# Attention, bilinear and PReLU layers in one kernel: the loops over token tiles written out on every engine

## The chip, the cores and the metric

One core of one Trainium2 chip. The metric is the device time of one execution in microseconds (us); lower is better. Before the change the median of three runs is 1547.98 us (1547.87 to 1548.39).

## The reference

Three layers follow one another on 4608 tokens of 512 values. Attention works in chunks of 64 tokens, and its heads are concatenated to `x`:

```
scores = q_c @ k_c.T / sqrt(64)                  # 8 heads of 64, per chunk of 64 tokens
attn   = exp(scores - max) / (sum + 1e-9)
x      = attn @ v_c                              # 4608 x 512
y      = ((x @ w1) * (x @ w2)) @ w3 @ w_out      # w1, w2: 512 x 1024; w3: 1024 x 1024; w_out: 1024 x 512
h      = y @ w_in                                # 512 x 2048
out    = (max(h, 0) + alpha * min(h, 0)) @ w_o   # w_o: 2048 x 512
```

Everything is float32.

## The kernel before

The kernel is written engine by engine, each with its own list of instructions and explicit waits on semaphores. No scheduler stands between: each engine works its list in order, and a wait holds everything behind it on that engine.

A dense product keeps its float32 accuracy by three matmuls (`product`, L274 to L280): each operand is split into a high half (a rounded copy, by ScalarE) and a low half (the rest, a subtraction by VectorE, L576), and high x high, low x high and high x low are summed in one bank of PSUM.

Tokens are worked in nine groups (GROUPS) of 512. The work has three stages.

- Opening, before about 66 us: w3 @ w_out is formed once (`w3o`) from 64 products, beside the attention of group 0. All values and waits in it are constants.
- Phase A, for each of the nine groups `t`: for each of eight slices `f` of 128 hidden columns, `dense` computes a and b (L276, L277 and L280 with `x` and `wab`), ScalarE copies a, VectorE multiplies it by b, both split the result, and `contract` multiplies it by `w3o` one slice later. Beside that runs the attention of group t+1, in four pairs of heads: `scores` (L291), `transpose_probs` (L304), `attend` (L316). At the end ScalarE copies `y_out` and stores it to `y_dram` (L528, L530).
- Phase B, for each of the nine groups: `hidden` (16 slices, `y_hl` with `wio`), PReLU on VectorE, split, `output` two slices later (`wio` with `g_hl`), then ScalarE copies and stores four tiles of `out`.

The buffers of a group alternate, so a loop over groups does two groups in one pass. The loops are hardware loops (`Fori`): the engine runs one stored body several times, its loop variable is a register, and the waits and addresses in the body that depend on it are worked out from registers. On TensorE the loops cover groups 0 to 7 in four passes, (0, 1), (2, 3), (4, 5) and (6, 7), in phase A and again in phase B; group 8 stands behind each loop, written out. On ScalarE and VectorE group 0 is written out (it also prepares weights), the loop has three passes, (1, 2), (3, 4) and (5, 6), and groups 7 and 8 are written out. SyncE loads the stages of q, k and v in a loop (`load_pair`, for groups 2 to 8) and y in another (`load_y`, 2 to 8). GpSimd builds the block-diagonal k in a loop (`build`, groups 1 to 8).

What an engine's body does before it reaches its own next group is only to wait on semaphores; no engine waits for all others at the end of a pass.

Of the kernel before, what the change touches and what calls it, by code (L numbers as in the profile page):

```python
# [35 lines left out]
def attention_bilinear_prelu(  # L36
# [10 lines left out]
    GROUPS, PAIRS, _, _, TOK = qkv.shape  # L47
# [18 lines left out]
    def slot(r):  # L66
        return r % RAW_SLOTS if r < B0 else r % 2
# [4 lines left out]
    def last_in_slot(r):  # L72
        return max((i for i in range(r) if slot(i) == slot(r)), default=None)
# [9 lines left out]
    with ExitStack() as ctx:  # L83
# [102 lines left out]
        @block.sync  # L186
        def _(sp):
            def load_pair(g, hp):
                s = hp % STAGES
                n = PAIRS * g + hp  # L190
                if not (isinstance(n, int) and n < STAGES):

                    sp.wait_ge(heads_ready, n - STAGES + 1)
                    sp.sem_inc(sp_turn, 1)
                sp.dma_start(stage[s][:, :, :], qkv[g, hp]).then_inc(stage_loaded[s], 16)

            def load_raw(r, src, cols):
                before = last_in_slot(r)
                if before is not None:
                    sp.wait_ge(w_hi_ready, before + 1)  # L200
                    sp.wait_ge(w_lo_ready, before + 1)
                sp.dma_start(raw[slot(r)][:, 0:cols], src).then_inc(raw_loaded[slot(r)], 16)  # L202

            def load_y(g):
                if isinstance(g, int):
                    sp.wait_ge(y_stored, 16 * (g + 2))
                if not (isinstance(g, int) and g == 0):
                    sp.wait_ge(y_lo_ready, NY * g)
                    sp.sem_inc(sp_turn, 1)
                sp.dma_start(y_in[:, :, :], y_dram[g]).then_inc(y_loaded, 16)  # L210

            for f in range(FA):
                load_raw(C1 + f, w3t_wo[f], W)
                if f % 2:
                    load_pair(0, f // 2)
                if f == 0:
                    sp.dma_start(alpha_sb[:, :], alpha).then_inc(alpha_loaded, 16)
            for f in range(FA):
                load_raw(C2 + f, w3t_rest[f], TOK)
            for f in range(FA):  # L220
                load_raw(A0 + f, w_ab[f].rearrange("p a k c -> p (a k c)"), W)
                if f % 2:
                    load_pair(1, f // 2)
            with sp.Fori(1, GROUPS - 1) as t:
                for hp in range(PAIRS):
                    load_pair(t + 1, hp)

            sp.wait_ge(heads_ready, PAIRS * GROUPS)
            load_y(0)
            for f in range(FB):  # L230
                load_raw(B0 + f, w_in_out[f], W)
                if f == 4:
                    load_y(1)
            sp.wait_ge(y_stored, 16 * (GROUPS + 1))
            with sp.Fori(2, GROUPS) as t:
                load_y(t)


        @block.gpsimd
        def _(pool):  # L240
            for i in range(2):
                nc.gpsimd.memset(k_bd[i][:, :, :], 0.0).then_inc(diag_zeroed, 1)
            nc.gpsimd.memset(probs_t[:, :, :, :], 0.0).then_inc(probs_t_zeroed, 1)
            nc.gpsimd.memset(ident[:, :], 0.0).then_inc(ident_zeroed, 1)
            pool.wait_ge(ident_zeroed, 1)
            nc.gpsimd.affine_select(out=ident[:, :], in_=ident[:, :], compare_op=ALU.not_equal, fill=1.0,
                                    base=0, pattern=[[-1, P]], channel_multiplier=1).then_inc(ident_ready, 1)
            pool.wait_ge(diag_zeroed, 2)
            pool.wait_ge(ident_ready, 1)

            def build(g, hp):
                s = hp % 2
                n = PAIRS * g + hp
                pool.wait_ge(stage_loaded[hp], 16 * (g + 1))
                if not (isinstance(n, int) and n < 2):
                    pool.wait_ge(scores_ready, n - 1)
                pool.sem_inc(pool_turn, 1)
                for h in range(2):
                    part = slice(D * h, D * h + D)
                    nc.gpsimd.tensor_copy(  # L260
                        k_bd[s][part, :, part],
                        stage[hp][part, 1, :].rearrange("p (c k) -> p c k", k=D),
                    ).then_inc(diag_built, 1)

            for hp in range(PAIRS):
                build(0, hp)
            with pool.Fori(0, GROUPS - 1) as t:
                for hp in range(PAIRS):
                    build(t + 1, hp)

# [2 lines left out]
        def _(pe):  # L273
# [108 lines left out]
                        contract(f - 1)  # L382
                contract(FA - 1)

            with pe.Fori(0, GROUPS - 1, 2) as t:
                phase_a(t, 0, True)
                phase_a(t + 1, 1, True)
            phase_a(GROUPS - 1, 0, False)

            def phase_b(t, par):  # L390
                def hidden(f):
                    pe.wait_ge(w_hi_ready, B0 + f + 1)
                    pe.wait_ge(w_lo_ready, B0 + f + 1)
                    pe.wait_ge(g_ready, FB * t + f + 1)
                    for k in range(NY):
                        mm = product(bank[4 + f % 4][:, :], lambda e: wio[f][:, e, P * k:P * k + P],
                                     lambda e: y_hl[par][:, e, k, :], k == 0, k == NY - 1)
                    mm.then_inc(h_ready, 1)

                def output(f):  # L400
                    pe.wait_ge(g_hi_ready, FB * t + f + 1)
                    pe.wait_ge(g_lo_ready, FB * t + f + 1)
                    if f == 0:
                        pe.wait_ge(y_free, NY * GROUPS + NY)
                    for i in range(TS):
                        if f == 0:
                            pe.wait_ge(out_copied, TS * t + i + 1)
                        mm = product(bank[i][:, :], lambda e: g_hl[f % 4][:, e, P * i:P * i + P],
                                     lambda e: wio[f][:, e, TOK:W], f == 0, f == FB - 1)
                        if f == FB - 1:  # L410
                            mm.then_inc(out_ready, 1)

                pe.wait_ge(y_hi_ready, NY * t + NY)
                pe.wait_ge(y_lo_ready, NY * t + NY)
                for f in range(FB):
                    hidden(f)
                    if f >= 2:
                        output(f - 2)
                output(FB - 2)
                output(FB - 1)  # L420

            with pe.Fori(0, GROUPS - 1, 2) as t:
                phase_b(t, 0)
                phase_b(t + 1, 1)
            phase_b(GROUPS - 1, 0)
# [17 lines left out]
        def _(act):  # L443
# [91 lines left out]
                    nc.scalar.copy(y_hl[par][:, HI, n, :], y_in[:, n, :]).then_inc(y_hi_ready, 1)  # L535

            phase_a(0, 0, first=True)
            with act.Fori(1, GROUPS - 2, 2) as t:
                phase_a(t, 1)
                phase_a(t + 1, 0)  # L540
            phase_a(GROUPS - 2, 1)
# [2 lines left out]
            def phase_b(t, par, first=False, last=False):  # L544
                for f in range(FB):
                    act.wait_ge(g_ready, FB * t + f + 5)
                    nc.scalar.copy(g_hl[f % 4][:, HI, :], g_sb[f % 2][:, :]).then_inc(g_hi_ready, 1)  # L547
                    if first and 1 <= f <= FB - B_EARLY:
                        split_hi(B0 + f + B_EARLY - 1)
                    if not last and f == FB - 4:  # L550
                        y_hi(t + 1, 1 - par)
                if first:
                    act.wait_ge(y_stored, 16 * (GROUPS + 1))
                act.wait_ge(out_stored, 16 * TS * (t + 1))
                for i in range(TS):
                    act.wait_ge(out_ready, TS * t + i + 1)
                    nc.scalar.copy(o_sb[:, i, :], bank[i][:, :]).then_inc(out_copied, 1)  # L557
                    act.wait_ge(out_copied, TS * t + TS + i + 1)
                    act.dma_start(out[bass.ds(TOK * t + P * i, P), :], o_sb[:, i, :]).then_inc(out_stored, 16)

            phase_b(0, 0, first=True)
            with act.Fori(1, GROUPS - 2, 2) as t:
                phase_b(t, 1)
                phase_b(t + 1, 0)
            phase_b(GROUPS - 2, 1)
# [5 lines left out]
        def _(dve):  # L571
# [87 lines left out]
                        split_lo(B0 + f - 3)  # L659

            phase_a(0, 0, first=True)
            with dve.Fori(1, GROUPS - 2, 2) as t:
                phase_a(t, 1)
                phase_a(t + 1, 0)
            phase_a(GROUPS - 2, 1)
# [24 lines left out]

            dve.wait_ge(alpha_loaded, 16)
            phase_b(0, 0, first=True)
            with dve.Fori(1, GROUPS - 2, 2) as t:
                phase_b(t, 1)
                phase_b(t + 1, 0)
            phase_b(GROUPS - 2, 1)
# [47 lines left out]
```

## Time and profile before

| | |
|---|---|
| median of three runs | 1547.98 us |
| the profiled execution | 1547.35 us |
| its span, first to last instruction | 1545.5 us |
| mean granted clock of TensorE | 0.996 |
| instructions in the profile | 18721 |
| DMA, mean over the span | 49 GB/s |
| instruction queues | q8: 51 packets, 0.84 MB; q14: 11 packets, 0.09 MB |

PE is TensorE's matmuls, PEld its weight loads, DVE is VectorE, ACT is ScalarE, POOL is GpSimd and SP is SyncE. Matmuls overlap: one takes longer (0.39 us for 512 columns) than the step from one to the next, so the starts in the timeline are what to read. A row of the timeline has start, duration, engine, line, operation, out<-in and, in brackets, idle time ahead of it and what ended it; "issue" there means that nothing in the profile ended it. The granted clock (PEclk) is a share of 2.4 GHz: 1.00 is that level, and 0.50 the level of 1.2 GHz. A queue's row has packets, megabytes and the share of the DMA engines' time.

### The profile page before, as it was taken

The numbers are of one execution on the slowest core, as the hardware profiler recorded it, in microseconds if no ns is written. First come the engines' busy times: TensorE is split into PE (matmuls) and PEld (weight loads), VectorE is DVE, ScalarE is ACT, GpSimd is POOL, SyncE is SP. The second block draws the span as 40 slices with busy tenths as digits, with TensorE's granted clock in tenths as the row PEclk, the third lists the DMA queues.
The fourth block names the chain that finished last, engine by engine and source line by source line (L and its number), as shares of the span: only waits on it lengthen the run. The fifth ranks groups of instructions, "written<-read, shape, count | busy, mean of one in ns | idle before, by whom it ended". The sixth has DMA issues, their size and how long they took to land.

```text
span 1545.5 us, 18721 instructions
## 1 busy us (share of the span) xinstructions
PE 1521.0 (98%) x7536; PEld 1248.1 (81%) x7536; DVE 598.2 (39%) x920; ACT 369.5 (24%) x669; POOL 48.9 (3%) x81
## 2 busy tenths in 40 slices
PE   7999989999999899999999999999999999999998
PEld 6788878887888788888888888888888888888887
DVE  5543323332333233333364443433434443433433
ACT  4433222322222222222222111111212111111211
POOL 2100000000000000000000000000000000000000
PEclk9999999999999999999999999999999999999999
DMA  6421111111111101011231000010101000010000
GB/s 231 157 89 69 42 70 42 69 41 70 42 65 45 70 21 61 28 55 50 101 109 69 1 28 27 0 54 0 54 0 54 0 27 27 0 54 0 28 0 28
DMA packets 18926, 76.44 MB, mean 49 GB/s; under 512 B 2224, under 2 KB 2224, under 8 KB 16560
## 3 DMA queue, kind: packets, MB, share of 16 engines
q1 hardware_dynamic: 12384, 56.64, 10.6%
q10 hardware_dynamic: 6480, 18.88, 3.1%
q8 instruction: 51, 0.84, 0.2%
q14 instruction: 11, 0.09, 0.0%
HBM read 56.63 MB, written 18.87 MB: 49 GB/s over the span
## 4 chain that ended last, share of the span: by engine, by line
PE 97%; issue 1%; DMA 1%; ACT 1%; DVE 0%; SPq 0%; ACTq 0%
PE bank L276 31%; PE bank L277 30%; PE bank L280 30%; PE bank L316 2%; PE bank L291 2%; PE bank L304 1%; DMA raw<-w3t_wo 1%; ACT probs_t L469 0%; DVE w3t L576 0%; DVE wo L576 0%; ACT o_sb L557 0%; SPq L202 0%; DVE probs L605 0%; DVE shifted L594 0%; DVE row_sum L597 0%
## 5 line engine op out<-in xcount | busy, mean ns | idle before, releaser
L679 DVE TENSOR_SCALAR g_sb<-bank,alpha_sb 128x512 f32<-128x512 f32 x144 | 108.2, 751 | 434.7 <-PE bank L280 434.7
L276 PE MATMUL bank<-x,wab 128*128 128x512 f32 x576 | 233.4, 405 | 12.0 <-issue 12.0
L547 ACT CAST g_hl<-g_sb 128x512 fp32r<-128x512 f32 x144 | 89.6, 622 | 593.4 <-DVE g_sb L681 593.4
L277 PE MATMUL bank<-x,wab 128*128 128x512 f32 x576 | 226.8, 394 | 0.0
L280 PE MATMUL bank<-x,wab 128*128 128x512 f32 x576 | 226.6, 393 | 0.0
L276 PE MATMUL bank<-wio,g_hl 128*128 128x512 f32 x576 | 224.1, 389 | 0.0
L280 PE MATMUL bank<-wio,g_hl 128*128 128x512 f32 x576 | 224.1, 389 | 0.0
L280 PE MATMUL bank<-y_hl,wio 128*128 128x512 f32 x576 | 224.1, 389 | 0.0
L277 PE MATMUL bank<-wio,g_hl 128*128 128x512 f32 x576 | 224.1, 389 | 0.0
L276 PE MATMUL bank<-y_hl,wio 128*128 128x512 f32 x576 | 224.1, 389 | 0.0
L277 PE MATMUL bank<-y_hl,wio 128*128 128x512 f32 x576 | 224.1, 389 | 0.0
L276 PEld LDWEIGHTS bank<-x,wab 128*128 128x128 f32 x576 | 109.4, 190 | 39.6 <-issue 18.6
L280 PEld LDWEIGHTS bank<-x,wab 128*128 128x128 f32 x576 | 109.4, 190 | 23.7
L277 PEld LDWEIGHTS bank<-wio,g_hl 128*128 128x128 f32 x576 | 108.2, 188 | 22.5
L280 PEld LDWEIGHTS bank<-y_hl,wio 128*128 128x128 f32 x576 | 108.2, 188 | 22.5
L276 PEld LDWEIGHTS bank<-wio,g_hl 128*128 128x128 f32 x576 | 108.1, 188 | 22.6
L276 PEld LDWEIGHTS bank<-y_hl,wio 128*128 128x128 f32 x576 | 108.2, 188 | 22.4
L277 PEld LDWEIGHTS bank<-x,wab 128*128 128x128 f32 x576 | 109.6, 190 | 20.6
L277 PEld LDWEIGHTS bank<-y_hl,wio 128*128 128x128 f32 x576 | 108.0, 188 | 22.4
L280 PEld LDWEIGHTS bank<-wio,g_hl 128*128 128x128 f32 x576 | 108.0, 188 | 22.3
L648 DVE TENSOR_TENSOR ab<-bank,a_sb 128x512 f32<-128x512 f32 x72 | 49.6, 688 | 188.6 <-PE bank L280 188.6
L276 PE MATMUL bank<-ab_hl,w3o 128*128 128x512 f32 x288 | 113.0, 392 | 0.0
(56 smaller groups left out, 1478.7 us busy)
## 6 DMA issues: line engine op xcount, KB each, us to landing
stage<-qkv SPq DMA_DIRECT2D x36, 768.0 KB, 4.5
y_dram<-y_out ACTq DMA_DIRECT2D x9, 1024.0 KB, 3.9
y_in<-y_dram SPq DMA_DIRECT2D x9, 1024.0 KB, 4.8
out<-o_sb ACTq DMA_DIRECT2D x36, 256.0 KB, 2.0
raw<-w_in_out SPq DMA_DIRECT2D x16, 512.0 KB, 3.3
raw<-w3t_wo SPq DMA_DIRECT2D x8, 512.0 KB, 6.3
raw<-w_ab SPq DMA_DIRECT2D x8, 512.0 KB, 3.5
raw<-w3t_rest SPq DMA_DIRECT2D x8, 256.0 KB, 2.7
```

The source lines that it names most:

```text
L276: nc.tensor.matmul(dst, stat(HI), mov(HI), start=first, stop=False)
L277: nc.tensor.matmul(dst, stat(LO), mov(HI), start=False, stop=False)
L280: return nc.tensor.matmul(dst, stat(HI), mov(LO), start=False, stop=last)
L291: mm = nc.tensor.matmul(bank[BANK_S][half:half + D, P * (c // 2):P * (c // 2) + P], stage[hp][:, 0, D * c:D * c + D], k_bd[hp % 2][:, c, : ...
L304: mm = nc.tensor.transpose(bank[BANK_T][:, P * j:P * j + P], probs[:, P * j:P * j + P], ident[:, :])
L316: mm = nc.tensor.matmul(bank[BANK_T][D * h:D * h + D, P * j:P * j + P], v[:, j, h, :], probs_t[:, j, h, :], start=True, stop=True)
L547: nc.scalar.copy(g_hl[f % 4][:, HI, :], g_sb[f % 2][:, :]).then_inc(g_hi_ready, 1)
L648: nc.vector.tensor_tensor(ab[f % 2][:, :], bank[BANK_B][:, :], a_sb[f % 2][:, :], ALU.mult).then_inc(b_free, 1)
L679: nc.vector.tensor_scalar(g, h, 0.0, alpha_sb[:, f:f + 1], ALU.min, ALU.mult).then_inc(neg_ready, 1)
```

## The change

All nine `Fori` loops over groups become Python loops, which are written out when the program is built. Every pass becomes code of its own, with the group's number a constant in each wait and address. The bodies are not touched, nor is the order of the work on any engine. One line in `load_y` acts on it: it waits for `y_stored` where the group is a constant, so the loads of y for groups 2 to 8 get that wait as well, beside the one ahead of their loop.

```diff
--- before.py
+++ after.py
@@ SyncE
-            with sp.Fori(1, GROUPS - 1) as t:
+            for t in range(1, GROUPS - 1):
                 for hp in range(PAIRS):
                     load_pair(t + 1, hp)
...
-            with sp.Fori(2, GROUPS) as t:
+            for t in range(2, GROUPS):
                 load_y(t)
@@ GpSimd
-            with pool.Fori(0, GROUPS - 1) as t:
+            for t in range(0, GROUPS - 1):
                 for hp in range(PAIRS):
                     build(t + 1, hp)
@@ TensorE
-            with pe.Fori(0, GROUPS - 1, 2) as t:
+            for t in range(0, GROUPS - 1, 2):
                 phase_a(t, 0, True)
                 phase_a(t + 1, 1, True)
             phase_a(GROUPS - 1, 0, False)
...
-            with pe.Fori(0, GROUPS - 1, 2) as t:
+            for t in range(0, GROUPS - 1, 2):
                 phase_b(t, 0)
                 phase_b(t + 1, 1)
             phase_b(GROUPS - 1, 0)
@@ ScalarE, and the same on VectorE
             phase_a(0, 0, first=True)
-            with act.Fori(1, GROUPS - 2, 2) as t:
+            for t in range(1, GROUPS - 2, 2):
                 phase_a(t, 1)
                 phase_a(t + 1, 0)
             phase_a(GROUPS - 2, 1)
...
             phase_b(0, 0, first=True)
-            with act.Fori(1, GROUPS - 2, 2) as t:
+            for t in range(1, GROUPS - 2, 2):
                 phase_b(t, 1)
                 phase_b(t + 1, 0)
             phase_b(GROUPS - 2, 1)
```

## Rows read from the trace of the kernel before

**Rows 1.** The page: busy time of engines; the two queues that carry instructions.
```profile
PE 1521.0 (98%) x7536; PEld 1248.1 (81%) x7536; DVE 598.2 (39%) x920; ACT 369.5 (24%) x669; POOL 48.9 (3%) x81
...
q8 instruction: 51, 0.84, 0.2%
q14 instruction: 11, 0.09, 0.0%
```

**Rows 2.** Waits of TensorE's matmuls by releaser: total us, times, longest us.
```profile
PE bank L276 <- issue: 12.0, 3, 4.4
```

**Rows 3.** Stages: us; busy PE, PEld, DVE, ACT, POOL; clock; DMA share; GB/s.
```profile
65.81:141.85 76.04, 76.04 (x433) 62.11 (x432) 35.82 (x54) 27.21 (x49) 5.33 (x8) 1.00 0.24 84
141.85:221.99 80.14, 76.20 (x433) 61.96 (x432) 25.66 (x44) 24.07 (x48) 4.88 (x8) 1.00 0.16 57
221.99:299.46 77.47, 77.47 (x432) 63.19 (x433) 25.65 (x44) 19.96 (x40) 4.88 (x8) 0.98 0.15 52
...
379.35:458.24 78.89, 78.89 (x432) 64.10 (x433) 25.66 (x44) 19.96 (x40) 4.89 (x8) 0.96 0.15 51
616.54:692.58 76.04, 76.04 (x434) 62.12 (x432) 25.66 (x44) 22.01 (x44) 2.44 (x4) 1.00 0.09 35
65.81:692.58 626.77, 614.79 (x3458) 500.74 (x3456) 215.43 (x362) 181.31 (x357) 37.09 (x60) 0.99 0.16 55
844.92:931.96 87.04, 87.04 (x386) 72.07 (x384) 35.16 (x52) 14.38 (x24) 0.00 (x0) 1.00 0.07 24
```

**Rows 4.** Timeline of TensorE where its first loop jumps back, three times.
```profile
221.99 0.76 PE L276 MATMUL bank<-x,wab 128*128 128x512 f32 x1 [3.94 <-issue]
...
379.35 0.77 PE L276 MATMUL bank<-x,wab 128*128 128x512 f32 x1 [3.68 <-issue]
...
538.81 0.69 PE L276 MATMUL bank<-x,wab 128*128 128x512 f32 x1 [4.36 <-issue]
```

**Rows 5.** Timeline of TensorE: inside the first loop; the second loop's first jump.
```profile
141.62 0.39 PE L280 MATMUL bank<-ab_hl,w3o 128*128 128x512 f32 x1
141.85 0.39 PE L276 MATMUL bank<-x,wab 128*128 128x512 f32 x1
...
931.73 0.39 PE L280 MATMUL bank<-wio,g_hl 128*128 128x512 f32 x1
931.96 0.39 PE L276 MATMUL bank<-y_hl,wio 128*128 128x512 f32 x1
```

**Rows 6.** Busy time by stage again: the seven matmuls after the first jump back.
```profile
221.99:224.69 2.70, 2.70 (x7) 2.12 (x8) 0.00 (x0) 0.00 (x0) 0.00 (x0) 0.50 0.75 303
```

**Rows 7.** DMA queues, 215 to 222 us, about the first jump back.
```profile
q8 instruction: 2, 0.03, 1.7%
```

**Rows 8.** DMA queues, 757.86 to 931.96 us, the second loop's first pass.
```profile
q8 instruction: 6, 0.10, 0.2%
```

**Rows 9.** DMA queues, 931.96 to 1454 us, the second loop's later passes.
```profile
q10 hardware_dynamic: 3425, 6.23, 3.2%
q1 hardware_dynamic: 720, 5.24, 2.9%
q14 instruction: 2, 0.02, 0.0%
```

**Rows 10.** Timeline of TensorE: a scores step before the loops, and one inside.
```profile
40.08 0.39 PE L280 MATMUL bank<-wo,w3t 128*128 128x512 f32 x1
40.40 1.09 PE L291 MATMUL bank<-k_bd,stage 128*64 128x128 f32 x16
...
68.30 0.39 PE L280 MATMUL bank<-x,wab 128*128 128x512 f32 x1
68.62 1.09 PE L291 MATMUL bank<-k_bd,stage 128*64 128x128 f32 x16
```

**Rows 11.** Timeline, VectorE and TensorE: a group's last low half, and its reader.
```profile
212.85 0.69 DVE L576 TENSOR_TENSOR ab_hl<-ab,ab_hl 128x512 fp32r<-128x512 f32 x1 [0.69 <-ACT ab_hl L516]
...
215.17 0.39 PE L276 MATMUL bank<-ab_hl,w3o 128*128 128x512 f32 x1
```

More of the change, by code:

```diff
@@ L661, in _ @@
             phase_a(0, 0, first=True)
-            with dve.Fori(1, GROUPS - 2, 2) as t:
+            for t in range(1, GROUPS - 2, 2):
                 phase_a(t, 1)
@@ L692, in _ @@
             phase_b(0, 0, first=True)
-            with dve.Fori(1, GROUPS - 2, 2) as t:
+            for t in range(1, GROUPS - 2, 2):
                 phase_b(t, 1)
```

## The prediction

> **What bounds the kernel now.** I read the page first. TensorE's matmuls are busy 1521.0 us of a span of 1545.5 us, VectorE 598.2 and ScalarE 369.5 [rows 1]. So TensorE is the bound, and an edit can pay only where it gives TensorE idle time back or makes its matmuls start closer together. 24.5 us of the span have no matmul.
>
> Next I asked what TensorE waits for. One line matters: three waits, 12.0 of those 24.5 us, in front of the first product of a group in phase A, and no engine or transfer is named; the releaser is "issue" [rows 2]. The stage view shows where they are. Phase A runs eight groups with attention for the next group beside them, from 65.81 to 692.58 us. The first and the last of these take 76.04 us, with TensorE busy for all 76.04; of the six between, the second takes 80.14 and is busy for 76.20, the third takes 77.47 and the fifth 78.89 [rows 3]. The timeline shows the three holes, 3.94, 3.68 and 4.36 us [rows 4]. They stand after the second, fourth and sixth group, where TensorE's loop of two groups per pass jumps back. Inside a pass, where the same code goes from one group to the next without a jump (141.62 to 141.85), matmuls keep their step of 0.23 us; and so they do at the first jump back of the second loop (931.73 to 931.96) [rows 5].
>
> A hole has a tail. The seven matmuls from the end of the first one on ran at a granted clock of 0.50, the 1.2 GHz level, after TensorE had stood still; they took 2.70 us [rows 6], where seven steps of 0.23 are 1.6. The groups behind the holes show it as 77.47 and 78.89 us, fully busy, at clocks of 0.98 and 0.96 [rows 3]. "Busy" thus hides part of the price.
>
> Last, why one loop pays for its jump and the other doesn't. Two queues carry instructions; q8 moved 0.84 MB in 51 blocks, some 16 KB each [rows 1]. In the 7 us around the first hole q8 fetched twice [rows 7]. In the first pass of the second loop it fetched six times, without a hole; in the later passes, 931.96 to 1454 us, it is not in the list at all [rows 8, 9]. So I take q8 for TensorE's code: the second loop's body is held on the chip after one pass, the first loop's isn't, and its jump back has to wait until the start of the body has been fetched again.
>
> By the Trainium skill, "Runtime: NRT & Kernel Launch", section Instruction fetch mechanics, a taken branch to code outside the current two-page window stalls on a fetch. For the first loop the trace agrees [rows 4, 7]. By the letter of it the second loop's three jumps would stall too, and writing them out would give about as much again (1511 us); there the trace disagrees, with a step of 0.23 us and no fetch [rows 5, 9], so I add nothing.
>
> **The change part by part.**
> *TensorE, phase A.* Written out, the four passes are one straight stretch, like the inside of a pass, and the three jumps are gone. Eight groups at 76.04 us are 608.32; they now take 626.77 [rows 3]; the difference is 18.45 us. Split: 11.98 us are the holes proper, the other 6.47 the slow restart. Per jump that is 6.15 us. What is late next? Nothing seen: the group after a hole needs the next x, a free bank and the next weights, and the same waits are met at once at a group's start inside a pass [rows 5].
>
> *TensorE, phase B.* Three jumps go too, worth nothing: a group takes 87.04 us, all of it busy [rows 3], and the step holds across the jump [rows 5]. But code that was held is now fetched: three more passes at six blocks or a few more, some 18 fetches. The nearest rows price each at nothing, as the first pass had six with no matmul late [rows 8]; the dearest price is that of a jump, 6.15 us. I take 0, since a straight stretch is what will run.
>
> *Register work and constant waits on TensorE.* In a loop each wait's value comes from a register. If that delayed matmuls, an attention step inside the loop would start later than the same step in the opening, where values are constants already. It doesn't: last product to first scores matmul is 0.32 us in both (40.08 to 40.40, 68.30 to 68.62) [rows 10]. I take 0. The bounds: 0.09 us (0.32 less the step of 0.23) at each of 32 scores steps is 2.9 us of gain at most; a loss has no mechanism, as there are fewer instructions.
>
> *ScalarE and VectorE.* Their loops jump between other groups (after the third and the fifth, inside a pass of TensorE), where TensorE is busy throughout [rows 3]: gain 0. Their code now streams instead of being held; q14 had 11 blocks [rows 1] and 2 in those later passes of phase B [rows 9]. If such a block came late, what is queued behind is the copy or low half that TensorE waits for. The tightest place I found is a group's end: the last low half is done at 212.85 + 0.69 = 213.54 us, and the last contraction that reads it begins at 215.17 [rows 11]. So 1.63 us are covered; a stall as long as TensorE's own (4 us) would cost 2.4. I take 0: in the first and the last of the eight groups of phase A both engines run code that they meet for the first time, and these stand at 76.04 [rows 3].
>
> *SyncE and GpSimd.* Constant addresses for the loads of q, k, v and y; the loads of y gain a wait for a store that was waited for already before the loop. Behind such a wait stand only later loads of y, one per group of 87.04 us. Cost 0. GpSimd is busy 48.9 us [rows 1].
>
> **Sum.** 18.45 us. The profiled execution took 1547.35 us (1545.5 of span, 1.85 around it), so 1528.9 for it; the median of the runs, 1547.98, is 0.63 above it, so 1529.5 us, 1.2% less.
>
> **The rivals.**
> *Late code in phase B (slower).* Straight code takes away the held body, and fetches then share the DMA engines with each group's stores of out and load of y. For it: no row shows a fetch beside that quiet traffic, as there was none. Against: the first pass fetched six blocks beside heavier traffic. If one block per group came late in the six groups of the later passes, 6 x 6.15 = 36.9 us come back: 1566.4 us. From the fourth late block on (24.6 us) the kernel is slower than before.
> *Late code on ScalarE or VectorE (a part is lost).* 2.4 us at a group's end. In the four groups of phase A that ran from held code, that is 9.6 us: 1539.1.
> *The holes aren't the jump (no change).* If something met every second group held TensorE, say the store of y_out, it would do so again: 1548.0. For it: the page calls it "issue", which names nothing. Against: the same store follows every group, and the last of the eight has no hole behind it.
> *Not quite what it says.* If code still comes late once where a jump was, one hole of three stays, 6.15 us: 1535.7.
>
> **How the numbers follow.** Forecast 0.84; one hole left 0.04; late code on ScalarE or VectorE 0.04; no change 0.03; late code in phase B 0.05. What a measurement can tell from no change is 0.2%, 3.1 us. Faster: 0.84 + 0.04 + 0.04 less 0.01 for a loss of nearly all = 0.91; same 0.03 + 0.01 = 0.04; slower 0.05. The range runs from 1526.5 (the 2.9 us of register work, rounded) to 1539, which takes in one hole left and late code on ScalarE; some 0.1 is left out.
>
> **What would show it.** Right: no wait of TensorE with "issue" inside phase A; its eight groups 76.04 us each, at a clock of 1.00; phase B still 87.04 us a group; q8 fetching all along phase B, about one block in 25 to 30 us (174 us over six or seven). Wrong: a hole in phase B beside a q8 block; a group of phase A over 76.5 us; or a wait of a matmul for VectorE or ScalarE at a group's start. If the time falls by 12 us and not 18, the slow clock stayed without the holes.

## The result, and the profile after

The median fell from 1548.18 us (4 runs) to 1528.69 (1528.46 to 1528.84, 4 runs): ratio 0.9871, 95% interval 0.9856 to 0.9887. The forecast was 1529.5 us. The span went from 1545.5 to 1526.9 us.

The page after, its lines for the engines and the two instruction queues, and TensorE's waits:

```profile
PE 1514.9 (99%) x7536; PEld 1244.8 (82%) x7536; DVE 599.0 (39%) x920; ACT 369.6 (24%) x669; POOL 49.1 (3%) x81
...
q8 instruction: 61, 1.00, 0.3%
q14 instruction: 17, 0.14, 0.0%
...
PE bank L276 <- DVE wo L576: 7.1, 1, 7.1
PE bank L316 <- ACT probs_t L469: 0.8, 4, 0.2
```

Beside [rows 1, 2]: the wait with "issue" is gone, and what is left stands in the opening. TensorE's busy time fell too, by 6.1 us, since the slow restarts were counted as busy.

Busy time by stage after: the second and third group of phase A, all eight, a group of phase B, and its six groups after the second:

```profile
141.78:217.82 76.04, 76.04 (x433) 62.12 (x432) 25.66 (x44) 22.02 (x44) 4.89 (x8) 1.00 0.16 56
217.82:293.87 76.05, 76.05 (x434) 62.12 (x433) 25.66 (x44) 22.02 (x44) 4.89 (x8) 1.00 0.16 56
65.75:674.07 608.32, 608.32 (x3458) 496.95 (x3457) 216.18 (x362) 181.32 (x357) 37.23 (x61) 1.00 0.16 57
826.38:913.42 87.04, 87.04 (x385) 72.07 (x384) 35.16 (x52) 14.39 (x24) 0.00 (x0) 1.00 0.07 25
913.42:1435.66 522.24, 522.24 (x2305) 432.43 (x2304) 210.99 (x312) 86.35 (x144) 0.00 (x0) 1.00 0.06 23
```

Phase A's eight groups took 626.77 us [rows 3] and now take 608.32, 8 x 76.04 to the hundredth: 18.45 of the 18.6 us of span. Phase B's groups didn't change. In the six groups after the second, 913.42 to 1435.66 us, q8 now fetches, where it was not in the list before [rows 9], and nothing waits for it:

```profile
q8 instruction: 19, 0.31, 0.3%
q14 instruction: 6, 0.05, 0.0%
```

### The profile page after: what moved, and what is told of

Same layout as the page of the kernel before. It is cut to its first block, busy times and chain, and to the rows that moved or that the text cites. A ratio compares the mean times of both kernels' runs of the same rounds, so it can differ in the third digit from the quotient of the medians.

```text
span 1526.9 us, 17827 instructions
## 1 busy us (share of the span) xinstructions
PE 1514.9 (99%) x7536; PEld 1244.8 (82%) x7536; DVE 599.0 (39%) x920; ACT 369.6 (24%) x669; POOL 49.1 (3%) x81
## 4 chain that ended last, share of the span: by engine, by line
PE 99%; ACT 0%; DMA 0%; issue 0%; DVE 0%; ACTq 0%
PE bank L276 32%; PE bank L277 31%; PE bank L280 31%; PE bank L316 2%; PE bank L291 2%; PE bank L304 1%; ACT probs_t L469 0%; DMA raw<-w3t_wo 0%; ACT o_sb L557 0%; DVE w3t L576 0%; ACT w3t L455 0%; DVE wo L576 0%; ACT wo L455 0%; ACTq L559 0%
## 5 line engine op out<-in xcount | busy, mean ns | idle before, releaser
L276 PEld LDWEIGHTS bank<-x,wab 128*128 128x128 f32 x576 | 108.1, 188 | 26.0 <-issue 5.5
L280 PEld LDWEIGHTS bank<-x,wab 128*128 128x128 f32 x576 | 108.1, 188 | 23.1
L277 PEld LDWEIGHTS bank<-x,wab 128*128 128x128 f32 x576 | 108.3, 188 | 20.4
```

The costliest lines, as they stand in the source:

```text
L276: nc.tensor.matmul(dst, stat(HI), mov(HI), start=first, stop=False)
L277: nc.tensor.matmul(dst, stat(LO), mov(HI), start=False, stop=False)
L280: return nc.tensor.matmul(dst, stat(HI), mov(LO), start=False, stop=last)
```

## The experiments

Ratios are to the kernel before on the same chip, with 95% intervals. A "body" is the code of one pass of a loop on TensorE; a block is one fetch of q8, 16 KB. A body is called held when q8 fetches nothing in its later passes. Lengths are instructions counted in the program: phase B's body has 1644, two groups of 822, and the 19 blocks above went through six groups, so a block is some 260 of them (the texts below take 256).

**1. One loop alone** (`e1_pe_a_only`): only TensorE's loop of phase A is a Python loop.

```diff
-            with pe.Fori(0, GROUPS - 1, 2) as t:
+            for t in range(0, GROUPS - 1, 2):
                 phase_a(t, 0, True)
```

> The kernel before, with one loop written out: TensorE's over groups in phase A. All other loops stay, TensorE's of phase B too. Theory (the jumps back of this one loop are the whole loss): as the changed kernel, 1528.7 us, ratio 0.987 against the kernel before; eight groups of phase A at 76.04 us each, no wait with 'issue'. Rival (constant waits and addresses on ScalarE, VectorE or SyncE carry part of the gain, since all engines were changed): between 1529 and 1548 us, with groups of phase A over 76.04 us.

Measured: 1528.58 us, 0.9873 [0.9858, 0.9888]; eight groups of 76.04 us. The whole gain comes from this one loop. The rival falls.

**2. All but that loop** (`e2_all_but_pe_a`): the changed kernel with that line put back.

> The changed kernel with one loop put back: TensorE's over groups in phase A. Everything else is written out, phase B on TensorE too. Theory: the three holes and their slow restarts are back, 18.5 us, so 1547 to 1548 us (ratio 1.000 within 0.001 against the kernel before); phase B stays at 87.04 us a group, with code fetched all along. Rival (the other engines' loops carry part of the gain): under 1545 us. Rival (code streamed in phase B costs something that the changed kernel hides in its gain): over 1549 us.

Measured: 1545.72 us (1544.39 to 1549.1), 0.9988 [0.9979, 0.9997]. The holes are back (three waits with "issue", 10.9 us), and phase B stays at 87.04 us a group while q8 fetches 19 blocks. The median lies some 2 us under what was expected, between the theory and the first rival. In the profiled execution eight groups of phase A took 624.56 us, 2.2 less than in [rows 3], and 1.1 of that is shorter holes. Whether the other loops have a share in this isn't settled; run 1 leaves no room for one once the holes are gone.

**3. Four groups per pass in phase A** (`e3_pe_a_by_four`).

```diff
-            with pe.Fori(0, GROUPS - 1, 2) as t:
-                phase_a(t, 0, True)
-                phase_a(t + 1, 1, True)
+            with pe.Fori(0, GROUPS - 1, 4) as t:
+                for i in range(4):
+                    phase_a(t + i, i % 2, True)
```

> The kernel before, with TensorE's loop of phase A taking four groups per pass instead of two: two passes, one jump back instead of three, after the fourth group. All loops stay loops and the waits stay against registers. Theory (the price is per jump, 6.15 us by the mean of three, 5.3 to 6.7 by each): one hole of about 4 us before the fifth group, none before the third and seventh; 1547.98 - 12.3 = 1535.7 us (1535 to 1537), ratio 0.992. Rival (waits on registers slow the loop, or something that comes every second group holds TensorE): three holes, 1548 us.

Measured: 1534.77 us, 0.9914 [0.99, 0.9927], 0.2 us below the range. One hole, where the only jump is. TensorE about it:

```profile
369.86 0.39 PE L280 MATMUL bank<-ab_hl,w3o 128*128 128x512 f32 x1
373.93 0.60 PE L276 MATMUL bank<-x,wab 128*128 128x512 f32 x1 [3.68 <-issue]
```

The other boundaries keep their step, with all waits on registers still there: the six groups of phase A that are not beside the jump take 76.04 us each. The price is the jump's; "something every second group" falls.

**4. Is it the length of the body?** Waits that were met long ago are added to phase B's slices, so that its body grows and does no more work (phase A written out as in run 1).

```diff
                     pe.wait_ge(g_ready, FB * t + f + 1)
+                    for _ in range(5):          # 20 in e7_b_padded_more, 10 in e10_b_padded_ten
+                        pe.wait_ge(ident_ready, 1)
```

> As e1_pe_a_only, with ten waits that were met long ago added to each of the 16 slices of phase B on TensorE. They go two to an instruction, so the body of the loop over phase B grows by 160 instructions, from 1644 to 1804, by a count of the program in which each matmul is a weight load and a matmul and each float32 one two of both; the loop of phase A, which had the holes, counts 1806 the same way. Nothing else differs. Theory (what decides is whether a pass of the body stays held on the chip): phase B now fetches code in every pass and has a hole of about 4 us and a slow restart at each of its three jumps, 1528.7 + 18.5 = 1547 us (1544 to 1549). Rival (phase A's jump costs for another reason, its order of work or the store of y beside it, and phase B's is free because of what phase B does): no hole, 1528.7 us; the added waits alone are then seen, if at all, as a step of over 0.23 us inside a group.

The kernel that ran held five waits a slice, not the ten of that text: a body of 1740 instructions (6.8 blocks). Measured: 1528.73 us, no hole, and no q8 from 913 to 1430 us. So 6.8 blocks were held, and this run tells nothing of 1804.

> As e4_b_padded, with twenty added waits in each slice of phase B instead of ten: a body of 1964 instructions, 7.7 blocks of 16 KB. The body of e4_b_padded (1804) had no hole and no fetch after the first pass; by the fetch times it began at a block's start and fitted in seven. Theory: this one touches eight blocks, the block fetched ahead takes the place of the first, and each of three jumps costs a hole and a slow restart: 1547 us (1543 to 1549). Rival (eight blocks and more are held): no hole, 1528.7 us. Rival (phase B's order of work makes its jump free): no hole, 1528.7 us; e6_b_by_four tells these two apart.

Measured: 1532.33 us, 0.9898 [0.9882, 0.9915]. Code is fetched in every pass, and there is a hole at each jump, but of 0.7 to 0.8 us, not 4:

```profile
913.54 0.39 PE L280 MATMUL bank<-wio,g_hl 128*128 128x512 f32 x1
914.74 0.47 PE L276 MATMUL bank<-y_hl,wio 128*128 128x512 f32 x1 [0.81 <-issue]
```

> The kernel that ran as e4_b_padded held five added waits in each slice of phase B, 96 instructions in its loop's body and not 160: a body of 1740 (6.8 blocks of 16 KB), which was held. This one has the ten waits: 1804 instructions, 7.05 blocks, the length of phase A's body before (1806). Theory (held if it lies in seven blocks, not if it touches eight): no start in a block lets 7.05 blocks lie in seven, so code is fetched again in every pass, with the small hole of e7_b_padded_more (0.8 us, 1.2 us with the restart) at each of three jumps: 1530 to 1533 us. Rival (eight blocks are held when the eighth is only entered by a few instructions): no fetch after the first pass and 1528.7 us.

Measured: 1530.58 us, 0.989 [0.9873, 0.9906]. Two jumps were free with nothing fetched; at the third q8 fetched, twice within 0.19 us (1258.10 and 1258.29), and the first matmul came 5.0 us after the first of these, behind a hole of 1.8 us. Neither text had that: at 7.05 blocks, a little over seven, it went either way within one execution.

**5. A long body in phase B** (`e6_b_by_four`): four groups per pass, as in run 3, with phase A written out.

> As e1_pe_a_only, with TensorE's loop of phase B taking four groups per pass: two passes, one jump back, a body of 3286 instructions (12.8 blocks of 16 KB) that can't be held if phase A's 1806 could not. Work and waits per group are the same. Theory: code is fetched all through phase B, and there is one hole of about 4 us with a slow restart before the fifth group of phase B: 1528.7 + 6.15 = 1534.9 us (1534 to 1536.5). Rival (phase B's jump is free because of what phase B does): no hole, 1528.7 us.

Measured: 1528.66 us, 0.9875 [0.9858, 0.9891]. Code is fetched throughout, and q8 fetches twice at the jump, as at phase A's; yet the hole is 0.22 us. TensorE there, and the queue from 1083 to 1090 us:

```profile
1087.12 0.39 PE L280 MATMUL bank<-wio,g_hl 128*128 128x512 f32 x1
1087.72 0.49 PE L276 MATMUL bank<-y_hl,wio 128*128 128x512 f32 x1 [0.22 <-issue]
...
q8 instruction: 2, 0.03, 2.3%
```

By its time the rival won; by its fetches it didn't. So code that isn't held is not yet a price of 6 us, and something else sets the size. The first fetch began at 1084.42 us, 2.9 us before TensorE's next step was due (1087.35); in phase A of the kernel before it began at 216.56, 1.3 us before (217.89).

**6. The same body at another place** (`e5_a_shorter`, `e5_a_shorter_moved`).

```diff
                                      lambda e: x[par][:, e, k, :], k == 0, k == KX - 1,
+                                     low=not with_attention or f >= 5)
...   # e5_a_shorter_moved, and e8_moved_64 without the cut above; 20 waits in e9_moved_160
                 pe.wait_ge(w_lo_ready, s + 1)
+                for _ in range(8):
+                    pe.wait_ge(w_hi_ready, 1)
```

> The kernel before, all loops kept, with the low x high matmul of the dense products left out in slices 0 to 4 of groups 0 to 7 (part of the computation is left out). TensorE's body of phase A is 80 matmuls, 160 instructions, shorter: 1646, as long as that of phase B before (1644), which was held. The 320 matmuls less in four passes are 72.5 us at 0.2267 us each: 1475.5 us with the three holes, 1457 us without. Where the blocks of 16 KB (256 instructions) begin matters in the theory as it stands now: a jump back is free where the body lies in at most seven blocks, the eighth held one being the block fetched ahead. By the times of the fetches the loop of phase A begins shortly before the end of a block, so the shorter body still touches eight, and the body of phase B moves to touch eight: holes in both phases, six in all, 1490 to 1495 us. Rival (the number of instructions alone decides): no hole, 1457 us. Rival (phase A's jump costs for its order of work): three holes in phase A, none in phase B, 1475.5 us.

> As e5_a_shorter (the same part of the computation is left out), with 64 instructions of waits that are met already (eight waits, two to an instruction, in each of the 16 steps) in TensorE's opening, ahead of both loops: the bodies are the same, only moved by a quarter of a block of 16 KB. Theory: phase A's body now lies in seven blocks and phase B's too: no hole in either, 1457 us (1455 to 1460, the added waits included). Rival (number of instructions alone): no hole here and none without the move. Rival (phase A's order of work): three holes in phase A, 1475.5 us.

Measured: 1483.3 and 1472.26 us, one run each. Both missed in time. Part of that is the work left out: phase A's groups without a hole take 67.63 us, so the cut saved 67 us and not 72.5. Most of the rest is the size of phase B's holes, taken too large for the first run and at nothing for the second. What the two runs show lies in their traces. Unmoved, phase A has three holes of over 4 us, with a body as long as one that was held, and phase B has three of 0.28 to 0.52. Moved by 64 instructions, phase A has none, and from 200.48 to 600 us q8 is not in the list:

```profile
q1 hardware_dynamic: 2880, 15.73, 11.4%
q10 hardware_dynamic: 864, 6.29, 3.8%
q14 instruction: 2, 0.02, 0.0%
```

So what decides whether a body is held is neither its length alone nor phase A's order of work: the same instructions a quarter of a block further on are held. Phase B, moved to an unlucky place (I had placed it wrongly), now pays in two parts. It starts, runs two matmuls, and stops again; the second of its two fetches had begun at 846.38 us:

```profile
846.06 0.49 PE L276 MATMUL bank<-y_hl,wio 128*128 128x512 f32 x1 [0.29 <-issue]
846.39 0.39 PE L278 MATMUL bank<-y_hl,wio 128*128 128x512 f32 x1
848.82 0.39 PE L281 MATMUL bank<-y_hl,wio 128*128 128x512 f32 x1 [2.04 <-issue]
```

**7. All the work, only moved** (`e8_moved_64`, `e9_moved_160`).

> The kernel before, all loops and all work kept, with 64 instructions of waits that are met already in TensorE's opening (eight waits, two to an instruction, in each of its 16 steps): the loop bodies are the same, moved by a quarter of a block of 16 KB. The runs so far show two prices of a jump to code that isn't held: 4 us where the code fetched went block by block, two fetches in a row before the first matmul (216.5 and 219.6 us, matmul at 222.0), and 0.4 to 1 us where one fetch was enough (e6_b_by_four, e7_b_padded_more). Theory now: phase A's loop begins within the last few instructions of a block, so each jump back waits for two blocks. Moved, it still touches eight blocks and isn't held, but one fetch brings a quarter block or more to run on: holes of 1.5 to 2.5 us in place of 4, and less of the slow restart; 1534 to 1541 us. Rival (the price of a miss is fixed at 6.15 us in phase A): 1548 us. Rival (eight blocks are held after all, phase A's body touched nine): no hole, 1529 us.

> As e8_moved_64, with 160 instructions in place of 64: the loop of phase A begins near the middle of a block. Theory: as e8_moved_64, since the place within the block matters only near its end: holes of 1.5 to 2.5 us in phase A, 1534 to 1541 us, 160 waits in the opening included (under 1 us). Rival (the price is fixed): 1548 us. Rival (eight blocks held): 1529 us.

Measured: 1536.15 us, 0.9926 [0.9909, 0.9943], and 1544.01, 0.9978 [0.9968, 0.9987]. The kernel before gets 11 us faster by 64 instructions that do nothing. In `e8_moved_64` the first jump, the clock behind it, and the queue from 215 to 222 us and from 215 to 219.26, where the first matmul starts:

```profile
219.26 0.47 PE L276 MATMUL bank<-x,wab 128*128 128x512 f32 x1 [1.13 <-issue]
...
219.26:221.90 2.64, 2.64 (x12) 2.15 (x12) 0.00 (x0) 1.05 (x3) 0.00 (x0) 1.00 0.15 59
...
q8 instruction: 2, 0.03, 1.7%
...
q8 instruction: 1, 0.02, 1.4%
```

As many fetches as in [rows 7], but the matmul no longer comes behind both: here the second begins at 219.51 us, after the matmul, and in the kernel before at 219.66, 2.3 us ahead of it. The hole is 1.13 us instead of 3.94, and the clock stays at 1.00 where it was 0.50 [rows 6]. Phase A's groups behave the same in both runs (76.0 to 77.7 us). Its holes are 1.1 to 1.5 us, less than the expected 1.5 to 2.5; that `e8_moved_64` lay in its range is part luck, since two holes of 1.26 us in phase B weren't expected. `e9_moved_160` missed its range (1534 to 1541) in phase B: three holes of up to 2.7 us, each behind two matmuls, as if the loop now began near a block's end. The first two are followed by a clock of 0.65 and 0.50, the third by 1.00; the first:

```profile
918.32 0.40 PE L277 MATMUL bank<-y_hl,wio 128*128 128x512 f32 x1
921.40 0.40 PE L280 MATMUL bank<-y_hl,wio 128*128 128x512 f32 x1 [2.68 <-issue]
...
921.40:925.00 3.60, 3.60 (x11) 2.85 (x11) 0.03 (x1) 0.00 (x0) 0.00 (x0) 0.65 0.21 79
```

## Why the prediction was right

*The sum.* 18.45 us were forecast for phase A and 18.45 measured; the median came 0.8 us under the forecast. The split was a little off: the three groups that end at a hole took 80.14, 79.89 and 80.57 us, 12.5 more than 76.04 each, and the three behind took 77.47, 78.89 and 77.73, 6.0 more, so 12.5 are the late start and 6.0 the slow restart, not 11.98 and 6.47. Run 1 gives the gain with this one loop changed, run 3 shows that it goes by the jump.

*Phase B at 0.* Right: 87.04 us a group, some 18 new fetches forecast and 19 found in the later passes, none waited for. Run 2 has the same fetches and the same groups.

*Register work, ScalarE, VectorE, SyncE at 0.* Right: run 1 leaves the loops of ScalarE, VectorE, SyncE and GpSimd in place and loses nothing, and in run 3 groups with every wait on a register take 76.04 us.

*Why only one loop paid.* "Held" and "not held" was right: where a body was held, no fetch and no hole; moving it can make it held (run 6). What I had not seen is that the place of the body against the blocks of 16 KB decides. The runs fit this: a body that lies in seven blocks is held, one that reaches well into an eighth is not. Held were 1644 and 1740 instructions (6.4 and 6.8 blocks) and 1646 after the move; not held were 1806 and 1964, 1646 before the move, and 1644 in `e9_moved_160`. With the 1646 before the move q8 fetched nine times a pass (199 to 340 us), though 6.4 blocks of code can touch eight at most; moving the 1806 by 64 took a pass from ten fetches to nine. That the limit is seven is an inference from these counts; that the place decides is shown by the runs that only move code.

*The price of a miss.* Here the prediction was too simple. For its slower case it took 6.15 us as what any late block would cost (36.9 us for six). The runs found holes of 0.2 to 1.8 us in most places, and larger ones of two kinds: 3.3 to 4.5 us where the first matmul came only behind two fetches 3.0 to 3.6 us apart, and 2.0 to 2.7 us behind the first two matmuls of phase B. Phase A's 6.15 us was of the first kind: its fetches began at 216.56 and 219.66 us, and the first matmul came at 221.99. That such a loop begins near a block's end fits, and is again an inference. What sets the smaller holes stays open: from the first fetch to the first matmul were 2.8 us in `e8_moved_64`, 3.3 in `e6_b_by_four`, 3.8 to 3.9 in `e7_b_padded_more` and 5.0 in `e10_b_padded_ten`, and the fetch began 2.9 us ahead of the next step in phase B (`e6_b_by_four`) and 1.3 in phase A.

## What to carry to other kernels

If the bounding engine stops at a loop's jump with no releaser, and its instruction queue fetches at that moment, the price is in the rows: hole plus slow restart, times the jumps. A body that is fetched in no later pass has nothing to give. Writing out the one loop that pays was enough here. Straight code was fetched in time everywhere: in the changed kernel q8 fetched 61 blocks, and no matmul waited with "issue". A loop left as it is depends on code far ahead of it: 64 added instructions took 11 us off this kernel, and with 160 only 3 us were left of that.

## What the runs showed of the hardware

- TensorE's holes at jumps and the mean granted clock in the 2.7 us behind them: all of up to 1.82 us left it at 1.00. Of six of 1.96 to 2.70 us (`e5_a_shorter_moved`, `e9_moved_160`), four were followed by 0.50 to 0.70, and two (2.23 and 2.50 us) by 1.00. All ten of 3.29 us and more (the kernel before and runs 2, 3 and `e5_a_shorter`) were followed by 0.50 to 0.66.
- In `e8_moved_64`, two jumps of phase B fetched and the third of the same loop did not; `e10_b_padded_ten` had it the other way round. So near the limit the same jump of the same code can go either way within one execution. Why stays open.
